# Key growth moved to GpSimd in the attention stage of a fused attention and gated MLP kernel, with fill products removed

**Profiler page.** The page is one execution under the profiler, slowest core; times in us unless marked ns, Lnnn a source line. Parts: engine busy times, 40 slices in busy tenths (PEclk is TensorE's granted clock), DMA queues, the critical chain, the costliest instruction groups (busy, mean ns, idle before and its releaser), DMA issues.

```text
span 700.7 us, 13094 instructions
## 1 busy us (share of the span) xinstructions
PE 691.8 (99%) x5507; PEld 662.2 (95%) x5507; DVE 408.9 (58%) x731; ACT 238.7 (34%) x436; POOL 82.4 (12%) x95
## 2 busy tenths in 40 slices
PE   8999999999999999999999999999999999999997
PEld 8988899999999999999999999999989999998997
DVE  7979956648556548556525233286563555556254
ACT  6557424425423415324304222273033205213310
POOL 1111000000000000000000312134032003203000
PEclk9999999999999999999999999999999999999999
DMA  8991111322112212110002304230130030001001
GB/s 246 288 274 51 55 56 56 120 66 87 59 55 56 89 55 90 55 42 7 30 1 80 113 1 168 75 96 1 36 100 1 1 118 19 1 29 39 1 1 70
DMA packets 28428, 48.84 MB, mean 70 GB/s; under 512 B 3040, under 2 KB 14528, under 8 KB 28368
## 3 DMA queue, kind: packets, MB, share of 16 engines
q1 hardware_dynamic: 25168, 43.27, 20.4%
q10 hardware_dynamic: 3200, 4.72, 1.9%
HBM read 38.54 MB, written 9.44 MB: 68 GB/s over the span
## 4 chain that ended last, share of the span: by engine, by line
PE 94%; DVE 3%; DMA 1%; issue 1%; ACT 0%; SPq 0%; DVEq 0%
PE ps_m L49 14%; PE ps_m L51 14%; PE ps_m L50 14%; PE psum L51 12%; PE psum L50 12%; PE psum L49 12%; PE ps_yu L809 5%; PE ps_sc L782 3%; PE ps_yu L831 1%; PE ps_m L704 1%; PE ps_m L762 1%; PE ps_sc L793 1%; PE ps_yu L693 1%; PE ps_m L809 1%; DMA v<-v_rows_dram 1%; PE ps_m L715 1%
## 5 line engine op out<-in xcount | busy, mean ns | idle before, releaser
L49 PE MATMUL ps_m<-hid_h,w_h 128*128 128x384 f32 x288 | 98.5, 342 | 1.1 <-DVE w_l L593 1.1
L49 PE MATMUL ps_m<-uT_h,w_h 128*128 128x384 f32 x288 | 98.2, 341 | 0.5 <-DVE w_l L593 0.5
L51 PE MATMUL ps_m<-hid_h,w_l 128*128 128x384 f32 x288 | 96.4, 335 | 0.0
L51 PE MATMUL ps_m<-uT_h,w_l 128*128 128x384 f32 x288 | 96.4, 335 | 0.0
L50 PE MATMUL ps_m<-uT_l,w_h 128*128 128x384 f32 x288 | 96.3, 334 | 0.0
L50 PE MATMUL ps_m<-hid_l,w_h 128*128 128x384 f32 x288 | 96.3, 334 | 0.0
L513 DVE SCALAR_TENSOR_TENSOR hid_l<-ps_m,hid_h 128x384 fp32r<-128x384 f32 x96 | 52.7, 555 | 58.4 <-ACT hid_h L43 58.4
L43 ACT ACTIVATE hid_h<-ps_m 128x384 fp32r<-128x384 f32 x96 | 46.7, 490 | 104.0 <-PE ps_m L51 103.9
L49 PE MATMUL psum<-w_sgT_h,vn_h 128*128 128x384 f32 x192 | 64.1, 334 | 0.0
L50 PE MATMUL psum<-w_sgT_l,vn_h 128*128 128x384 f32 x192 | 64.1, 334 | 0.0
L51 PE MATMUL psum<-w_sgT_h,vn_l 128*128 128x384 f32 x192 | 64.1, 334 | 0.0
(11 more groups left out here) (155 smaller groups left out, 1429.0 us busy)
## 6 DMA issues: line engine op xcount, KB each, us to landing
fkq<-fkq_dram SPq DMA_DIRECT2D x71, 224.0 KB, 3.2
v<-v_rows_dram SPq DMA_DIRECT2D x24, 256.0 KB, 4.0
w_raw<-moe_w_ch_dram SPq DMA_DIRECT2D x8, 576.0 KB, 7.3
x_dram<-stage ACTq DMA_DIRECT2D x8, 576.0 KB, 3.0
out_dram<-o_sb SPq DMA_DIRECT2D x24, 192.0 KB, 1.9
x_a<-x_dram SPq DMA_DIRECT2D x2, 1152.0 KB, 6.2
w_sgT_raw<-moe_w_sgT_dram SPq DMA_DIRECT2D x6, 384.0 KB, 5.4
x_b<-x_dram SPq DMA_DIRECT2D x2, 1152.0 KB, 7.4
```

The lines of the kernel that those rows point to most:

```text
L49: nc.tensor.matmul(out, lh, rh, start=start, stop=False)
L51: return nc.tensor.matmul(out, ll, rh, start=False, stop=stop)
```

**Old kernel.**

| what | value |
|---|---|
| median of three runs | 702.47 us |
| profiled execution, its own time | 702.42 us |
| its span | 700.7 us |
| busy over the span: PE, DVE, ACT, POOL | 99%, 58%, 34%, 12% |
| granted TensorE clock, all slices | 1.00 |
| start of the scans (L540) of chunks 3, 4, 5 | 21.79, 28.75, 35.72 us |
| 28 to 42 us: PE, DVE, ACT, POOL busy | 14.00, 13.41, 9.40, 3.43 us of 14.00 |
| 28 to 42 us: DMA | 293 GB/s |
| 70 to 90 us: PE, DVE busy | 18.93, 17.11 us of 20.00 |

**Reference program.**

```python
# attention: q, k, v, f_logit are (4, 8, 768, 48)
f = 1.0 / (1.0 + np.exp(-f_logit))
for t in range(S):
    state = f[:, :, t, :, None] * state + np.einsum('bhd,bhe->bhde', k[:, :, t], v[:, :, t])
    y[:, :, t] = np.einsum('bhd,bhde->bhe', q[:, :, t], state)
x = y.transpose(0, 2, 1, 3).reshape(B, S, 384)
# first MLP: U (768, 32), V (32, 768), w_ch1 (384, 1536), w_ch2 (1536, 384)
h = x.transpose(0, 2, 1) @ U @ V
u = x + h.transpose(0, 2, 1)
x = u + np.maximum(u @ w_ch1, 0.0) @ w_ch2
# second MLP: w_in (384, 1024), w_sg (768, 768), w_out (512, 384)
h = gelu(x @ w_in); u, v = h[..., :512], h[..., 512:]
v_s = einsum('ts,bsd->btd', w_sg, layernorm(v) * g_ln) + b_sg[None, :, None]
out = x + (u * v_s) @ w_out
```

**Patch.** The growth of the keys of chunks 1 to 5 goes from VectorE to GpSimd (chunks 0 and from 6 on stay on VectorE). The 12 matmul records per chunk of identity products ahead of the scores of chunks 1 to 5 are taken out; those ahead of the output stay. The low half of U and the first half of V's low half go from GpSimd to VectorE; the second half of V stays on GpSimd and waits for the scores of chunk 5. In the first body, the low halves of weight pieces 2, 4, 5, 6 and 7 are made one to two items earlier in VectorE's list.

```diff
@@ -27,7 +27,6 @@
 RING = 3
 EPS = 1e-6
 WARM_UP = 18
-FILL_SCORES = 6
 FILL_OUTPUT = 6
 FILL_MIXED = 5
 FILL_SUM = 3
@@ -109,7 +108,7 @@
         x_hi, x_lo = sem("x_hi"), sem("x_lo")
         U_in, V_in = sem("U_in"), sem("V_in")
         w1_in, w2_in = [[sem(f"w{w}_in{i}") for i in range(4)] for w in (1, 2)]
-        w_hi, w_lo, piece_lo = sem("w_hi"), sem("w_lo"), sem("piece_lo")
+        w_hi, U_lo, V_lo, piece_lo = sem("w_hi"), sem("U_lo"), sem("V_lo"), sem("piece_lo")
         filled, hi_done, lo_done = sem("filled"), sem("hi_done"), sem("lo_done")
         x2_added, x2_done = sem("x2_added"), sem("x2_done")
         stage_free = later["stage_free"]
@@ -202,9 +201,6 @@
 
         def w2_piece(w, i):
             return w[:, 3 * i:3 * i + 3, :]
-
-        U_LO, V_LO = 1, 3
-
 
         def sync(sp):
             def load_f(n):
@@ -283,29 +279,25 @@
                 pool.wait_ge(decay_done, n + 1)
                 nc.gpsimd.tensor_copy(ends[:, n, :], fkq[:, n % RING, 0, :, P - 1]).then_inc(ends_done, 1)
 
-            def lo_of_U():
-                pool.wait_ge(w_hi, 1)
-                hi, lo = U_parts[:, :, :, 0, :], U_parts[:, :, :, 1, :]
-                nc.gpsimd.tensor_tensor(lo, U_raw_parts[:, :, :, 1, :], hi.bitcast(F32), ALU.subtract).then_inc(w_lo, 1)
-
-            def lo_of_V(half):
+            def grow_k(n):
+                k = fkq[:, n % RING, 1, :, :]
+                pool.wait_ge(scan_done, HP * (n + 1))
+                pool.wait_ge(k_in[n % RING], 16 * uses(n))
+                nc.gpsimd.tensor_tensor(k, k, growth[:, :, :], ALU.mult).then_inc(kd_done, 1)
+
+            def lo_of_V():
                 pool.wait_ge(w_hi, 2)
-                cols = slice(half * NT, (half + 1) * NT)
-                nc.gpsimd.tensor_tensor(Vs[1][:, cols], V_raws[1][:, cols], Vs[0][:, cols].bitcast(F32),
-                                        ALU.subtract).then_inc(w_lo, 1)
+                pool.wait_ge(scores_done, NC)
+                nc.gpsimd.tensor_tensor(Vs[1][:, NT:S], V_raws[1][:, NT:S], Vs[0][:, NT:S].bitcast(F32),
+                                        ALU.subtract).then_inc(V_lo, 1)
 
             constants()
             for n in range(CHUNKS):
                 ends_of(n)
-                if n == 3:
-                    pool.wait_ge(kd_done, 5)
-                    lo_of_U()
-                if n == 4:
-                    pool.wait_ge(kd_done, 6)
-                    lo_of_V(0)
-                if n == 5:
-                    pool.wait_ge(kd_done, 7)
-                    lo_of_V(1)
+                if n < NC - 1:
+                    grow_k(n + 1)
+                if n == NC - 1:
+                    lo_of_V()
             later["lo_of_weights"](pool)
             later["lo_of_x2"](pool)
 
@@ -586,6 +578,16 @@
                 nc.vector.tensor_tensor(xs[1][:, n % NC, :], y_bank(n)[:, 0:C], xs[0][:, n % NC, :].bitcast(F32),
                                         ALU.subtract).then_inc(x_lo, 1)
 
+            def lo_of_U():
+                dve.wait_ge(w_hi, 1)
+                hi, lo = U_parts[:, :, :, 0, :], U_parts[:, :, :, 1, :]
+                nc.vector.tensor_tensor(lo, U_raw_parts[:, :, :, 1, :], hi.bitcast(F32), ALU.subtract).then_inc(U_lo, 1)
+
+            def lo_of_V():
+                dve.wait_ge(w_hi, 2)
+                nc.vector.tensor_tensor(Vs[1][:, 0:NT], V_raws[1][:, 0:NT], Vs[0][:, 0:NT].bitcast(F32),
+                                        ALU.subtract).then_inc(V_lo, 1)
+
             def lo_of_piece(i):
                 dve.wait_ge(w_hi, 3 + i)
                 raw, hi, lo = [(w1_piece if i < 4 else w2_piece)(w, i % 4)
@@ -611,19 +613,22 @@
                 decay_q(0)
                 for n in range(NC - 1):
                     scan(n + 1)
-                    grow_k(n + 1)
                     mask(n)
                     decay_q(n + 1)
                     if n:
                         lo_of_x(n - 1)
                     update_state(n)
+                    if n == 3:
+                        lo_of_U()
+                    if n == 4:
+                        lo_of_V()
                 mask(NC - 1)
                 scan(NC)
                 grow_k(NC)
                 lo_of_x(NC - 2)
                 lo_of_piece(0)
 
-            PIECES = {(0, 3): 2, (0, 6): 3, (0, 8): 4, (1, 0): 5, (1, 1): 6, (1, 2): 7}
+            PIECES = {(0, 2): 2, (0, 6): 3, (0, 7): 4, (0, 9): 5, (1, 0): 6, (1, 1): 7}
 
             def mixed_parts(b):
                 for item in UTS[0:3]:
@@ -697,7 +702,7 @@
             def mix_x(b):
                 unless_first(pe, *emptied(b, G_MIX - 4))
                 if b == 0:
-                    pe.wait_ge(w_lo, U_LO)
+                    pe.wait_ge(U_lo, 1)
                 for n in range(NC):
                     pe.wait_ge(x_lo, b * NC + n + 1)
                     for i, part in enumerate(xs):
@@ -711,7 +716,7 @@
                 unless_first(pe, *emptied(b, group(item) - 4))
                 pe.wait_ge(*read(b, G_MIX))
                 if b == 0 and th == 0 and i == 0:
-                    pe.wait_ge(w_lo, V_LO)
+                    pe.wait_ge(V_lo, 2)
                 nc.tensor.matmul(out, mix[:, i * P:(i + 1) * P], Vs[0][:, th * NT:(th + 1) * NT],
                                  start=True, stop=False)
                 nc.tensor.matmul(out, mix[:, i * P:(i + 1) * P], Vs[1][:, th * NT:(th + 1) * NT],
@@ -761,10 +766,6 @@
                 for _ in range(products):
                     nc.tensor.matmul(out, ident[:, :], ident[:, :], start=True, stop=True)
 
-            def fill_scores(n):
-                unless_first(pe, mask_done, n - 1)
-                keep_busy(scores_banks(n)[:, 0, 0:P], FILL_SCORES)
-
             def fill_output(n):
                 unless_first(pe, x_lo, n - 1)
                 keep_busy(y_bank(n)[:, 0:P], FILL_OUTPUT)
@@ -838,8 +839,6 @@
                 keep_busy(ps_m[:, 3, 0:P], WARM_UP)
                 turn_kd(0)
                 for n in range(NC):
-                    if n:
-                        fill_scores(n)
                     scores_of(n)
                     if n:
                         turn_x(n - 1)
```

**Predicted.** VectorE was taken to limit the attention stage and TensorE everything behind the first body. Gains of 2.9 us in the stage and 1.2 us in the first body made 4.1 us, so 698.4 us, range 696.8 to 700.5.

**Outcome.** About level: a run takes 0.45% less time than it did.

| | before | changed |
|---|---|---|
| median | 702.98 us (702.18 to 704.59, 9 runs) | 700.07 us (698.68 to 700.86, 9 runs) |
| ratio to before, 95% interval | | 0.9955 (0.9945 to 0.9965) |
| profiled execution, its own time / its span | 702.42 / 700.7 us | 699.74 / 698.0 us |
| busy PE, DVE, ACT, POOL | 99, 58, 34, 12% | 98, 58, 34, 13% |
| scans of chunks 3, 4, 5 start | 21.79, 28.75, 35.72 us | 20.93, 27.38, 34.28 us |

The kernel is 2.9 us faster by the medians. The table already says where the rest is: up to the last product the changed kernel is 4.70 us ahead, and 2.0 us of that are lost behind the last instruction that computes.

What follows compares the result with a forecast made beforehand.

Steps and rivals of the forecast that it cites:

- 2.9 us for the attention stage: Gain up to the output of chunk 5: some 3.2 us summed, cut to 2.9 us for the transfer of chunk 6's gate.
- 1.2 us for the first body: First body: TensorE's waits of 0.46 and 1.06 us for low halves shrink; 1.2 of 1.5 us counted, VectorE being nearly full.
- The step of the prediction that failed: Behind the first body: TensorE is the limit and the gain stays, 4.1 us, giving 698.4 us.
- The terms named for it: Attention stage: 0.24 at the start, about 0.7, three times 0.46, less 1.0 for U and V, 1.8 at the mask.
- VectorE did become the limit: Stage before the first body: VectorE loses a 0.61 us pass over the keys, becomes the one limit; a chunk takes 6.5 us.
- the prediction's account of a chunk: Attention stage, 6.97 us a chunk: TensorE needs about 5.6 without identity products; VectorE saves 0.61, about 0.35 returned waiting for GpSimd.
- The reservation about the transfer: Gate of chunk 6: its transfer cannot come 3 us earlier and ScalarE's list holds back the transposes, so 2.9 us is left.
- The strongest way to the other side: Stage and body start: TensorE idles 0.7 us a chunk, its clock falls, 706 us; slower by over 0.5% had 0.05.

**Why the prediction was right, and the step that failed.**

Forecast were 698.4 us and a gain of 4.1 us; measured were 700.07 us and 2.9 us, a ratio of 0.9955 (0.9945 to 0.9965). The direction was right and the time lies in the range; but a gain over 0.5% had been given 0.66 and came out as one within 0.5%, which had 0.29. The terms forecast were 2.9 us for the attention stage, 1.2 us for the first body and nothing for the rest; measured in the profiled executions were 2.80, 1.90 and a loss of 2.01 us, which make 2.69 us. That the time came as near as it did is in part luck: a term too small by 0.7 us stood against one that was missing altogether.

**The main cause.** The gain comes from identity products taken out of a chain in which TensorE had no gap, and from weight pieces made before TensorE needs them. Together with the keys on GpSimd they make all that TensorE computes end 4.70 us earlier (691.99 instead of 696.69 us), and about 2 us of it are given back behind the last instruction, because the last store completes late: 3.9 instead of 1.9 us after its issue. The span ends 4.76 instead of 2.75 us behind the last VectorE instruction. The step of the prediction that failed is its last one, that behind the first body TensorE is the limit and the gain stays. The gain stayed for 600 us, up to the last product, and was then partly lost where no engine computes.

**What makes the store late.** Removing the identity products shortens TensorE's program by 120 records. With that count, the last 16 KB packet of the busy instruction queue starts 1.7 to 2.2 us after the last product, beside the last store, and one of the store's 16 completions is 0.7 to 1.9 us late, in all four traces that have it. The late one comes 0.82 to 0.83 us after that packet has ended, each time. With the removed count made up by narrow products that take their time inside TensorE's gaps, the packet starts 0.1 to 0.2 us before the last product ends, the 16th completion is at most 0.23 us late, and the span ends 2.7 to 3.0 us behind the last VectorE instruction, against 2.75 us in the kernel before; two such kernels took 698.08 and 697.50 us. With only the fill removed from the kernel before, everything computed ended 2.21 us earlier and the kernel took 701.86 us, 0.9992 of before (0.9981 to 1.0003). That the end is late with the shorter program, and that the lateness follows the packet, is shown by the traces. What it costs in the median is less sure: side by side the changed kernel took 698.83 us against 697.50, of which most was there before the last product in the traces, and in another set 698.13 against 698.08, with overlapping intervals. In that set three executions of the changed kernel without a trace were 1.3 to 1.5 us shorter than the one with a trace, so how often the last store is late is open. That the q8 packets are TensorE's instructions follows from their place moving when TensorE's program alone is changed. That the late completion and the instruction packet share one of the 16 DMA engines is an inference, as the trace doesn't say which engine carried a packet.

The Trainium skill, "DMA: Bandwidth & Descriptors", section "Queues, rings and completion order", has a DMA engine take turns between its queues packet by packet, and a completion land only after every earlier write of that engine, across its queues. By that rule the trace agrees: the data was through by 694.8 us, 15 completions stood at 694.77 us, and the one that was late came at 696.71 us, after the instruction packet of 694.20 to 695.89 us.

**The attention stage: right, but not as closely as it looks.** The forecast was 2.9 us, measured were 2.80 us (the output of chunk 5 starts at 43.57 instead of 46.37 us). The terms named for it make 3.1 us and not the 3.2 written, before 2.9 were left for the transfer. Counted from the scan of chunk 1 the gain is 3.11 us, and 0.31 us were lost ahead of it, where VectorE waited 0.88 instead of 0.45 us for a transfer of v; that loss was not in the forecast. In two more executions of the changed kernel the mask of chunk 5 came at 41.38 and 42.05 us instead of 41.71, so a tenth is less than the spread. VectorE did become the limit: from scan to scan 6.45 us were measured for a forecast of 6.5, against 6.97 before, and 6.90 us in the chunk that also makes U's low half, for a forecast of 7.0. The keys took GpSimd 1.27 us (estimated 1.35 from a smaller instruction), and VectorE waited 0.34 us for them (forecast 0.35). Of the stage's 2.80 us, the removed fill alone brings 2.22 us, as the run with only that edit shows, and by difference the keys on GpSimd with the moves of U and V bring 0.58 us (2.71 and 0.40 us if counted from the scan of chunk 1). The identity products were the larger part, though the prediction's account of a chunk is led by VectorE. The reservation about the transfer held too: it landed at 38.6 us as before, ScalarE waited 1.69 us for it instead of 0.28, and the chain to the output of chunk 5 runs through it.

The Trainium skill, "SBUF — State Buffer", section "Who interferes with whom", says that a VectorE instruction with two SBUF inputs contends with a GpSimd instruction that reads SBUF. By that rule the trace agrees: GpSimd's keys took 1.27 us beside a mask that reads PSUM and took 1.20 us (1.22 before), while GpSimd's half of V, started 0.11 us into a state update that reads SBUF twice, took 1.77 us, where 1.01 us had been measured beside a mask.

**The first body: mis-sized.** 1.2 us were counted, on the ground that VectorE is nearly full; measured were 1.90 us from the output of chunk 5 to the last product, in the changed kernel (4.70 less 2.80) and in the kernel with only the pieces moved, which took 700.85 us, 0.9972 of before (0.9960 to 0.9985). The two waits of 0.46 and 1.06 us went whole, and some 0.4 us of shorter gaps beside them. VectorE's work was not too much for the stretch, it was in the wrong order: one to two places earlier in its list was enough.

**The strongest way to the other side did not come.** It was that a TensorE left idle by the shorter fill would lose its clock and the kernel take 706 us. TensorE was idle for 0.64, 0.78 and 1.04 us ahead of three outputs, and its granted clock stayed at 1.00 from the first product to the last (the level of 2.4 GHz).

**What to carry to other kernels.**

Carry a gain to the end of the span, not only to the last stage that the profile calls busy: compare the last computing instruction and the landing of the last store in both traces before a difference is put down to the code that was edited. When a program's instruction count changes, its instruction transfers can move against everything else, and one beside the last store made the end 0.8 to 2 us later here; where such amounts matter, a count made up by cheap instructions in an engine's gap is a test of it that leaves the rest alone. And idle time of an engine that waits for a nearly full one can go by changing the order of the full one's list, without making it faster.

**What was not expected of the hardware.**

- The transfer of TensorE's instructions: 16 KB packets of 0.9 to 1.8 us, 21 to 26 us apart in the last 300 us but for the last two or three, and at the end one whose start against the last product went with the program's length: -0.2 to -0.1 us with the full program, +1.7 to +2.2 us with 120 records less, in eight traces.
- A store of 192 KB whose data is through 1.5 us after its issue can have one of 16 completions 1.9 us late, 0.8 us after the end of an instruction packet; by median the stores land in 1.9 us, and the latest of each trace in 2.7 to 4.2 us.
- The kernel's end of about 2.75 us behind its last VectorE instruction was the same to 0.03 us in three kernels with undisturbed last stores.
